# The first slots of an expert stage: which expert comes first, and where its products stand

### Which function is being tuned?

```python
def _attn_ref(q, k, v, proj):                      # 2 batches, 8 heads, 768 rows, 64 wide
    # six sign bits of q @ proj and k @ proj give every row a bucket
    mask = q_bucket[:, :, :, None] == k_bucket[:, :, None, :]
    scores = np.where(mask, scale * np.matmul(q, k.transpose(0, 1, 3, 2)), -1000000000.0)
    attn = np.exp(scores - np.max(scores, axis=-1, keepdims=True))
    attn = attn / (np.sum(attn, axis=-1, keepdims=True) + 1e-09)
    return np.matmul(attn, v)

def _moe_ref(x, w_gate, w_noise, noise, w1, w2):   # x 1536 x 512, w1 8 x 512 x 1024, w2 8 x 1024 x 512
    noisy_logits = x @ w_gate + np.log1p(np.exp(x @ w_noise)) * noise
    top2 = np.argpartition(-noisy_logits, 2, axis=1)[:, :2]
    # top2_w: softmax over the two chosen logits
    for e in range(E):
        for k in range(2):
            mask = top2[:, k] == e
            h = np.maximum(x[mask] @ w1[e], 0.0)
            out[mask] += top2_w[mask, k, None] * (h @ w2[e])
    return out

def _moe2_ref(x, w_in, w_out, a, b):               # w_in 512 x 2048, w_out 2048 x 512
    h = x @ w_in
    P = a[0] + a[1] * h + a[2] * h**2 + a[3] * h**3
    Q = 1.0 + np.abs(b[0]) * np.abs(h) + np.abs(b[1]) * h**2
    return (P / (Q + 1e-06)) @ w_out
```

### What does the change do?

The first batch's rows are routed in pair 4 (before: pair 6). In pair 5 VectorE and one matmul count which expert holds most of them, and this expert and expert 0 change places in a permutation through which all choices and weight loads go. Its weights are loaded in pairs 5 and 6, the raw copy into the memory of the second buffer of weights; GpSimd makes six of the eight remainders in these pairs and two behind the first group's scatters. Slot 0 is 128 rows of this expert from the first batch: they are gathered and turned in pair 7, and the one-hot sums go. Its first product, the turning of h and its second product stand among attention's last steps and the routing behind them, followed by 16 filler matmuls. Slot 1's h is now turned by TensorE, in the middle of slot 2's first product; VectorE's and ScalarE's work around slots 1 and 2 is put in another order, and the late slots' weights are made in slot 2 and turned in slot 27.

```diff
+    raw_lo = at("raw_lo", 32 * KB, [P, 2 * WCOLS], F)
...
+            def load_most(halves):
+
+                sp.wait_ge(order_set, 1)
+                most_e = sp.value_load(perm_i[0:1, 0:1], min_val=0, max_val=E - 1)
+                for half in halves:
+                    src = w1 if half < 2 else w2
+                    g = FF if half < 2 else DM
+                    src = src[bass.ds(most_e, 1)].rearrange("a (c p) f -> (a p) c f", p=P)
+                    c = 2 * CH // g
+                    part = half % 2
+                    dst = raw_lo[:, half * 2 * CH:(half + 1) * 2 * CH]
+                    sp.dma_start(dst.rearrange("p (c f) -> p c f", f=g),
+                                 src[:, part * c:part * c + c, :]).then_inc(first_loaded[half], 16)
...
             refill(PAIRS - 3, 1, False, True)
+            load_most((0, 1))
             refill(PAIRS - 2, 0, False, False)
+            load_most((2, 3))
             zero_gap(E - 1)
+            sp.wait_ge(scattered, 16 * 2 * T)
+            for g in range(Q):
+                quad_load(sp, 0, P, g)
             sp.wait_ge(tile_split, (PAIRS - 1) * NTILES)
-            sp.wait_ge(scattered, 16 * 2 * LOADED)
-            for g in range(Q):
-                quad = slice(g * (P // Q), (g + 1) * (P // Q))
...
+            sp.wait_ge(second_ready, 1)
+            row = sp.value_load(second_row[0:1, 0:1], min_val=0, max_val=E * REGION - P)
             sp.wait_ge(gaps_zeroed, 16 * E)
             sp.wait_ge(scattered, 16 * 2 * NT)
             for g in range(1, Q, 2):
                 quad_load(sp, 1, row, g)
+            sp.wait_ge(rows_ready, 1)
+            row = sp.value_load(slot_row[0:1, 2:3], min_val=0, max_val=E * REGION - P)
             sp.wait_ge(x_turned, 1)
+            for g in range(1, Q, 2):
+                quad_load(sp, 0, row, g)
+            sp.wait_ge(x_turned, 2)
 
             with sp.Fori(1, E) as e:
-                stream(e, lambda n: expert_chunk(e, n))
+                real = sp.value_load(perm_i[0:1, bass.ds(e, 1)], min_val=0, max_val=E - 1)
...
+            def first_split(n):
+
+                if n % 2 == 0:
+                    pool.wait_ge(hi_loaded[n // 2], 16)
+                    pool.wait_ge(first_loaded[n // 2], 16)
+                pool.tensor_tensor(of_chunk(0, 1, n), raw_lo[:, n * CH:n * CH + CH], of_chunk(0, 0, n).bitcast(F), ALU.subtract).then_inc(split_done, 1)
...
+                        if n == PAIRS - 3 and r == 1:
                             first_cast(0)
-                first_split(n, par)
-                if first:
-                    first_cast(1)
+                        if n == PAIRS - 3 and r == 3:
+                            first_cast(1)
+                            first_split(0)
+                            first_split(1)
+                            pool.wait_ge(split_done, 2)
+                        if n == PAIRS - 2 and r == 1:
+                            first_split(2)
+                            pool.wait_ge(split_done, 3)
+                        if n == PAIRS - 2 and r == 3:
+                            first_split(3)
+                            first_split(4)
+                            first_split(5)
...
                     for kk in range(2):
                         pool.indirect_dma_start(x_slots, bass.IndirectOffsetOnAxis(ap=pos_i[:, kk, i:i + 1], axis=0),
                                                 x_sb[:, i].rearrange("p g c j -> p (g c j)"), None).then_inc(scattered, 16)
+                if g == 0:
+                    first_split(6)
+                    first_split(7)
+                    pool.wait_ge(xT_hi, 1)
+                    pool.tensor_tensor(xT[:, 0, 1, :], x0_t[:], xT[:, 0, 0, :].bitcast(F), ALU.subtract).then_inc(xT_ready, 1)
 
             pool.wait_ge(x_done, PAIRS * T)
-            for loaded in xg_loaded:
-                pool.wait_ge(loaded, 16 * Q)
+            for i, loaded in enumerate(xg_loaded):
+                pool.wait_ge(loaded, (2 - i) * 16 * Q)
...
-                if (n, t, pt) == (PAIRS - 2, 3, 1):
+                if (n, t, pt) == (PAIRS - 4, 4, 1):
                     soft(0)
                 if (n, t, pt) == (PAIRS - 1, T - 2, 2):
                     soft(1)
+                if (n, t, pt) == (PAIRS - 1, T - 1, 2):
+                    act.wait_ge(x_turned, 1)
+                    act.activation(xT[:, 0, 0, :], x0_t[:], ACT.Copy).then_inc(xT_hi, 1)
 
...
-            def first_rows(i):
-
-                pe.wait_ge(first_made, i - LOADED + 1)
-                if i == LOADED:
-                    pe.wait_ge(xg_loaded[0], 16 * Q)
-                    pe.matmul(ps_t[:, 0:DM], ident[:], x0_rows[:], start=True, stop=False)
-                mm = pe.matmul(ps_t[:, 0:DM], first_oh[:, i - LOADED, :], x_sb[:, i].rearrange("p g c j -> p (g c j)"),
-                               start=False, stop=(i == NT - 1))
-                if i == NT - 1:
-                    mm.then_inc(first_summed, 1)
+            def count_first():
+
+                pe.wait_ge(chosen0, 1)
+                pe.wait_ge(route_const, 12)
+                pe.matmul(ps_m[:, 0:T * E], ones[:], sel0[:].rearrange("p t e -> p (t e)"), start=True, stop=True).then_inc(counted, 1)
 
             def point(n, half, par, t, pt, last):
                 if last:
@@ -1180,6 +1195,10 @@
                     if (t, pt) == (T - 1, 1):
                         ranks(1)
                     return
+                if (n, t, pt) == (PAIRS - 3, 0, 2):
+                    count_first()
+                if (n, t, pt) == (PAIRS - 3, 2, 0):
+                    pe.wait_ge(count_read, 1)
...
+                    pe.wait_ge(exp_done[0], PAIRS * T)
+                    up(0, 0, range(1))
...
-                    for i in range(LOADED, NT - 3):
-                        first_rows(i)
-                    keep_clock(1)
+                    up(0, 0, range(1, DC))
                     ranks(3)
-                    for i in range(NT - 3, NT):
-                        first_rows(i)
-                    keep_clock(3)
-                    pe.wait_ge(x0_summed, 1)
-                    for c in range(DC):
-                        mm = pe.transpose(x0_bank[:, c * P:c * P + P], x0_sum[:, c * P:c * P + P], ident[:])
-                    mm.then_inc(x_turned, 1)
-                    keep_clock(3)
+                    turn_h(0)
+                    first_down()
+                    keep_clock(16)
...
+            def up(i, par, part_of=range(DC)):
+
+                e = expert_of(i)
+                buf = e % 2
+                if part_of[0] == 0:
+                    pe.wait_ge(split_done, e * CHUNKS + CHUNKS // 2)
+                    if isinstance(i, int) and i == 1:
+                        pe.wait_ge(x_done, PAIRS * T)
+                    elif isinstance(i, int) and i == 2:
+                        pe.wait_ge(relu_done, 1)
+                    elif has(i, 3):
+                        pe.wait_ge(relu_done, i)
+                        pe.wait_ge(relu_rest, i - 2)
+                    pe.wait_ge(xT_ready, i + 1)
+                for c in part_of:
+                    for part, wpart in ((0, 0), (0, 1), (1, 0)):
+                        for o in range(FF // 512):
+                            col = c * FF + o * 512
+                            mm = pe.matmul(h_bank(i)[:, o * 512:o * 512 + 512], xT[:, par, part, c * P:c * P + P],
+                                           w_r[:, buf, wpart, col:col + 512],
+                                           start=(c == 0 and part == 0 and wpart == 0),
+                                           stop=(c == DC - 1 and part == 1))
+                if part_of[-1] == DC - 1:
+                    mm.then_inc(h_ready, 1)
+
+            def turn_h(i):
+                pe.wait_ge(relu_done, i + 1)
+                if not isinstance(i, int) or i > 0:
+                    pe.wait_ge(hT_ready, i)
+                for c in range(FC):
+                    mm = pe.transpose(ps_s[1][:, c * P:c * P + P], h_sb[:, c * P:c * P + P], ident[:])
...
+            def first_down():
+
+                pe.wait_ge(split_done, CHUNKS)
+                for these in (((0, 0), (0, 1)), ((1, 0),)):
+                    pe.wait_ge(hT_hi if len(these) == 2 else hT_ready, 1)
+                    for c in range(FC):
+                        for half, whalf in these:
+                            col = WCOLS + c * DM
+                            mm = pe.matmul(ps_o[:, :], hT[:, half, c * P:c * P + P], w_r[:, 0, whalf, col:col + DM],
+                                           start=(c == 0 and half == 0 and whalf == 0), stop=(c == FC - 1 and half == 1))
+                mm.then_inc(slot_done, 1)
+
...
-                up(i, par)
+                    up(1, par)
+                    pe.wait_ge(tables_ready, 1)
+                    return
                 if isinstance(i, int) and i == 2:
+                    up(2, par, range(DC // 2))
+                    turn_h(1)
+                    up(2, par, range(DC // 2, DC))
```

(136 more changed lines are left out.)

278 lines of the change are left out of this document (73 added, 205 removed).

### What does the profiler show before the change?

One profiled execution on the slowest core, in us unless ns is written; L12 is line 12 of the kernel. 1 busy time (PEld: TensorE's weight loads), 2 busy tenths in 40 slices (PEclk: granted clock), 3 DMA queues, 4 the chain that ended last, 5 costly groups with the idle time before them and its releaser, 6 DMA issues.

```text
span 912.8 us, 17748 instructions
## 1 busy us (share of the span) xinstructions
PE 887.4 (97%) x5360; PEld 766.8 (84%) x5361; DVE 710.8 (78%) x1460; ACT 549.8 (60%) x1093; POOL 453.2 (50%) x365
## 2 busy tenths in 40 slices
PE   5999999999998999999999999999899999999998
PEld 4888888888876788888888888888799999999997
DVE  7888998899787667777777766664998788787776
ACT  4787778778752434444344333442777777777775
POOL 5734353335444655655645556516676653553221
PEclk9999999999999999999999999999999999999999
DMA  7895365443337988978979688719310200200000
GB/s 178 219 251 144 104 150 143 124 124 82 116 140 247 282 265 270 297 246 263 311 237 284 219 255 271 258 60 286 105 59 24 82 24 0 80 23 1 36 1 34
DMA packets 85213, 143.60 MB, mean 157 GB/s; under 512 B 12579, under 2 KB 44579, under 8 KB 84643
## 3 DMA queue, kind: packets, MB, share of 16 engines
q1 hardware_dynamic: 44240, 72.45, 27.0%
q0 software_dynamic: 19328, 54.53, 18.4%
q10 hardware_dynamic: 21586, 15.87, 6.1%
HBM read 122.90 MB, written 19.92 MB: 156 GB/s over the span
## 4 chain that ended last, share of the span: by engine, by line
PE 64%; ACT 1%; DVE 1%; issue 0%; ACTq 0%; POOLq 0%; DVEq 0%
PE ps_s L1272 17%; PE ps_o L1298 17%; PE ps_s L1368 13%; PE ps_t L1353 7%; PE ps_s L1353 4%; PE ps_m L1353 3%; PE ps_s L1298 1%; DVE v L1826 0%; PE ps_o L1336 0%; PE ps_t L1403 0%; ACT r L1028 0%; PE ps_s L1379 0%; DVE g_r L1848 0%; PE ps_m L1403 0%; ACT r L1031 0%
## 5 line engine op out<-in xcount | busy, mean ns | idle before, releaser
L629 POOL TENSOR_TENSOR w_r<-raw,w_r 128x1024 f32 (+1 forms) x72 | 171.6, 2399 | 109.2 <-DMA raw<-in_moe_w 49.6
L1272 PE MATMUL ps_s<-w_r,xT 128*128 (+1 forms) x744 | 174.1, 390 | 2.7 <-DVE xT L1673 2.6
L1298 PE MATMUL ps_o<-w_r,hT 128*128 x720 | 168.6, 390 | 0.7 <-DVE hT L1756 0.7
L1272 PEld LDWEIGHTS ps_s<-w_r,xT 128*128 128x128 f32 x744 | 139.6, 188 | 32.7 <-issue 4.0
L1298 PEld LDWEIGHTS ps_o<-w_r,hT 128*128 128x128 f32 x720 | 135.1, 188 | 28.9 <-issue 1.1
L1744 DVE TENSOR_SCALAR h_sb<-ps_s 32x256 f32<-32x256 f32 x232 | 98.5, 425 | 74.2 <-PE ps_s L1272 71.5
L955 ACT ACTIVATE h_sb<-ps_s 32x256 f32<-32x256 f32 x232 | 86.8, 374 | 113.2 <-PE ps_s L1272 110.8
L1368 PE MATMUL ps_s<-w_r,g_r 128*128 128x512 f32 x549 | 137.4, 395 | 3.0 <-DVE g_r L1860 3.0
L790 POOL TENSOR_TENSOR m<-q,g_r 128x384 f32<-128x384 f32 x64 | 65.9, 1029 | 115.7 <-DVE g_r L1848 115.5
L1368 PEld LDWEIGHTS ps_s<-w_r,g_r 128*128 128x128 f32 x549 | 101.7, 188 | 21.7 <-issue 3.3
L852 ACT ACTIVATE probT<-ps_t 128x768 f32<-128x768 f32 x93 | 75.6, 813 | 46.1 <-PE ps_t L1125 46.1
(11 more groups left out here) (281 smaller groups left out, 1557.5 us busy)
## 6 DMA issues: line engine op xcount, KB each, us to landing
w_r<-in_moe_w POOLq DMA_DIRECT2D x32, 1024.0 KB, 8.4
raw<-in_moe_w SPq DMA_DIRECT2D x56, 512.0 KB, 4.0
q_in<-in_q SPq DMA_DIRECT2D x56, 176.0 KB, 3.4
k_in<-in_k SPq DMA_DIRECT2D x56, 176.0 KB, 3.7
y_slots<-y_sb ACTq DMA_DIRECT2D x31, 256.0 KB, 3.9
xg<-x_slots ACTq DMA_DIRECT2D x118, 64.0 KB, 4.4
raw<-in_moe_w SPq DMA_DIRECT2D x16, 256.0 KB, 3.3
raw<-in_moe_w_in SPq DMA_DIRECT2D x8, 512.0 KB, 4.8
```

The lines of the kernel that those rows point to most:

```text
L629: pool.tensor_tensor(of_chunk(buf, 1, n), raw[:, par, :], of_chunk(buf, 0, n).bitcast(F), ALU.subtract).then_inc(split_done, 1)
L1272: mm = pe.matmul(ps_s[0][:, o * 512:o * 512 + 512], xT[:, par, part, c * P:c * P + P], w_r[:, buf, wpart, col:col + 512], start=(c == 0 an ...
L1298: mm = pe.matmul(y_bank(i), hT_of(i)[:, half, c * P:c * P + P], w_r[:, buf, whalf, col:col + DM], start=(c == 0 and half == 0 and whalf == 0),
```

### What were the times without the change?

| what | value |
|---|---|
| median of 3 timed executions | 917.53 us (915.43 to 918.37) |
| the profiled execution's own time | 914.37 us |
| its span in the trace | 912.8 us |
| TensorE matmul (PE) busy | 887.4 us, 97% |
| VectorE (DVE) busy | 710.8 us, 78% |
| ScalarE (ACT) busy | 549.8 us, 60% |
| GpSimd (POOL) busy | 453.2 us, 50% |
| granted TensorE clock, mean | 1.00 |
| TensorE's share of the chain that ended last | 64% |

### Faster or slower?

Change in run time: +0.43%.

| | before | changed |
|---|---|---|
| median | 917.66 us, 18 runs (914.49 to 920.32) | 921.84 us, 18 runs (917.91 to 926.61) |
| span of the profiled execution | 912.8 us | 922.9 us |
| its mean granted clock | 1.000 | 0.989 |

The ratio is 1.0043, with a 95% interval of 1.0031 to 1.0055: 4.2 us slower, where 6 us faster had been forecast. The traced execution of before is among its fastest and that of the changed kernel among its slower ones, so the traces are 10.1 us apart and not 4.2; they show where time goes, and the medians how much. One correction to the description ahead: the raw copy of the first weights lies in the place of their own remainder, not in the second buffer of weights.

The account below looks back on a forecast made before the run. TensorE was taken to bound the kernel before and after. About 6.4 us gained between attention and the slots, against 0.5 us for new work in the pairs, gave 917.5 - 6.0 = 911.5 us, between 907.5 and 916.

Parts of the forecast that it names:

- Slot 0 leaves the seam: Between attention and the gapless slots, ending at 310.07 us: without slot 0, slot 1's second product starts near 302.7 to 303.2.
- the late transposes: End of the stretch between attention and the slots, 309.41 to 310.07 us: their 0.66 us are only moved, not saved.
- Slot 1's start stays near 290: Slot 1's first product, at 289.72 us before: chain to its rows unmoved, up to a microsecond lost to slot 0's six matmuls.
- The new work in the pairs costs 0.5 us: Pair 5's some thirteen small VectorE operations (about 3 us) and 8 MB of weights in two pairs: 0.5 us lost.
- The slots run without a gap once three are under way: Slots after attention: taken to run without a gap on TensorE once three of them are under way.
- The strongest way to the other side: Pairs 5 and 6: late tiles, last scatter some 6 us later, 10 us lost in all, 921 us; slower had chance 0.08.
- the forecast gain: Whole kernel: 6.0 us less, from 917.5 to 911.5 us; faster by over 0.3% had chance 0.78.

### Why was the prediction wrong?

**The main cause: GpSimd's remainders run beside VectorE operations that then wait for them.** The change puts three subtracts of 128x1024 (2.34 us each) in pair 6 where VectorE turns the choices into one-hots, and the late slots' weights in slot 2 beside the next expert's subtracts. There a cast took 1.79 us for 0.16, a one-hot 2.35 for 0.26, a weight 2.48 for 0.40 and their sum 3.03 for 0.96; the first three ended within 0.2 us of a subtract's end, the sum 0.8 us behind one. TensorE is fed through VectorE in both places: it idled 3.66 and 3.25 us. With one wait that keeps the subtracts off the choices, and the late weights made in slot 28, the kernel took 915.94 us instead of 921.84, and the ratio to the kernel before went from 1.0043 to 0.9971 (0.9953 to 0.9988). In the other direction, the kernel before with two useless subtracts at the same place took 922.68 us against 918.04, ratio 1.0046. The first collision is the one that is shown alone: with only the wait added, and the loads of the weights left as they were, the kernel took 918.63 us (ratio 1.0002, 0.9980 to 1.0024). With only the late weights moved it took 920.34, an interval that overlaps that of 921.84, so a gain from that alone is not shown; and what this collision costs differed between executions (a wait of TensorE of 3.25 us in one, 1.13 in another).

The Trainium skill describes this on the page "SBUF — State Buffer", section "Who interferes with whom": VectorE and GpSimd share a pair of ports. A cast, a copy or a tensor_scalar in a mode that uses this pair excludes a GpSimd instruction, a tensor_tensor with both inputs in SBUF excludes one that reads SBUF, and the one that comes second waits for the whole instruction. This case's trace agrees: the held operations are a cast, tensor_scalars and tensor_tensors with SBUF operands only, and a reduction of 128x768 from PSUM stayed at 0.96 us beside a subtract (229.81 us). A tensor_scalar of 128x1 kept its 0.16 us there too (230.81 us), so not every one of that kind is held.

**Each of the two stalls was followed by a lower clock.** Behind the 3.66 us the granted clock was 0.88, 0.50 and 0.77 in three windows of 4 us, that is 2 x 4 x (0.12 + 0.50 + 0.23) = 6.8 us at the 1.2 GHz level instead of 2.4, or 3.4 us of TensorE's work; behind the 3.25 us it was 0.65 and 0.93 in two windows, by the same sum 3.4 us at half clock. With the subtracts kept off, the windows from 228 to 244 us all read 1.00. The Trainium skill's page "TensorE: Matmul & The Clock Gate", section "What's actually happening", says that an idle TensorE is put at half rate; the trace agrees for these two. Over all runs the changed kernel's median granted clock was 0.9895 (18 runs), that of the kernel before 0.996 (29 runs). Multiplying each time by its clock gives an estimate of what the kernels would take at the full clock: 913.8 us before (of 918.04, the median of these 29 runs) and 912.3 changed (of 921.84), so that the change loses 5.3 us more to the clock and gains 1.5 elsewhere. With both collisions taken apart the estimate is 910.0 us: of the 5.9 us that this brings in the medians, 2.3 are time at the full clock and 3.6 are clock.

Where stalls alone are compared, a lower clock is frequent behind them and not certain. At the start of the dense stage every trace has one long wait of TensorE. Waits of 3.76 and 3.91 us were followed by 6.8 us at half clock, three of 2.81 to 2.86 us by 3.4 us, one of 2.96 us (the kernel before) and one of 2.20 us by none.

Step by step:

- *Slot 0 leaves the seam, about 7.1 us before the late transposes are counted.* Right. From the last scores of attention to slot 1's second product it was 49.8 us and became 42.7, 7.1 us less. Turning the late weights in slot 27 cost 0.7 us, as reckoned (0.66).
- *Slot 1's start stays near 290, at most a microsecond lost for the six matmuls ahead of the last transposes.* Right for the six matmuls, wrong for the place, which moved with attention. The product started at 299.03 us and not at 289.72, and 8.2 of these 9.3 us are attention's delay. Against the last scores it came 1.1 us later (30.8 for 29.7 us). The six waited 1.41 us for slot 0's remainder on GpSimd and took 1.6 us, and 2.75 in an execution whose clock fell there, where slot 1's first product came 32.5 us behind the last scores. Moved back, it came at 29.7 us again, but the ratio to the kernel before did not move (0.9971 with them ahead, 0.9972 behind).
- *The new work in the pairs costs 0.5 us.* This is the step that failed. I priced VectorE's new operations by their count and by the engine's free tenth, and GpSimd's not at all. Pairs 4 to 6 took 101.0 us instead of 95.1. Without the collision in pair 6 they took 97.3. So 2.2 us went to the work moved forward and the counting, two smaller held operations included, where 0.5 had been forecast, and 3.7 us to the collision. The fall of its clock comes almost wholly on top, since it lies behind pair 6.
- *The slots run without a gap once three are under way.* True of the kernel before; the change put VectorE's late weights there, and with them the second products of slots 2 and 3 were 16.0 us apart in one trace and 12.3 in another, without them 10.9.
- *The strongest way to the other side: VectorE's and GpSimd's new work and the bunched loads delay the tiles of pairs 5 and 6, and two remainders hold up the last scatter, 921 us.* The time came out there, at 921.84, but mostly by another way, so that the agreement is luck: pair 6 waited for the choices, not for tiles (the waits for tiles were at most 0.7 us), and the last scatter was not held by the remainders ahead of it but by the late pair 6 and the six matmuls. The chance of 0.08 was too small for a delay of pairs 5 and 6 that the prediction itself could name.

How far the forecast gain can be had: with the collisions apart the ratio of 0.9971 is 2.7 us, and the estimate at the full clock 3.8 us (913.8 to 910.0). Two traced executions at full clock, one of the kernel before (914.37 us) and one with slot 0's matmuls moved back too (908.93 us), are 5.4 us apart; by the estimate it is 4.6 us for this variant (913.5 to 908.9, on its chip).

What stays open: the traces also show a half clock near the kernel's start (3.4 to 10.2 us long in five of the seven executions that were traced) and at the start of the dense stage (3.4 to 6.8 us in the same five), in variants of either kernel. Near the start all seven traces have the same three waits of TensorE (0.9, 1.6 and 1.0 us), so these don't tell the executions apart. The timed runs of one kernel differ by up to 10 us (914.5 to 924.4 with only the wait added), and in the changed kernel time and clock go together (correlation -0.88). Why some executions keep the full clock there was not tested. Nor was it tested whether the routing in pairs 4 and 5 can be had for less than its 2.2 us, or how much of this is one new operation of 0.16 us in pair 5 that was held to 1.15 beside GpSimd's work on a tile.

### What carries over to other kernels?

An engine that is half idle is not free: before moving GpSimd work, list what VectorE does in the same microseconds, and keep casts, tensor_scalars and two-operand operations on SBUF out of its way, or let GpSimd wait for them with one semaphore. A tiny operation whose time equals the rest of a long one on the neighbour engine is the sign to look for in the timeline: the held time counts as busy, and the wait shows only one or two engines further on. A stall on a saturated TensorE costs more than its length when the clock falls behind it, so a change that trades a short known filler for an unplanned wait can lose.

### What was not expected of the hardware?

- A cast of 128x12 took 0.16 us alone and 1.79 us beside a GpSimd subtract; a one-hot of 128x96 took 0.26 and 2.35 us. What they took was what was left of the subtract, not their own length. GpSimd can be the one held: a subtract of 2.4 us took 3.1 beside a VectorE sum.
- A stall of 3.66 us was followed by 6.8 us at half clock, so it cost about twice its length; one of 1.57 us at the same place (the kernel before with two subtracts) was not followed by any, and nor was one of 2.96 us at the start of the dense stage (the kernel before).
- Two executions of seven that were traced had the full clock almost throughout, and one of them was of a variant of the changed kernel, at 908.93 us.
